# New issue orders for a chunked recurrence on five engines, and the first tile of the gated layer ahead of its second group of weights

### Which function is being tuned?

```python
# 1: recurrence over 768 steps, batch 4, heads 8, state 40 x 40 per head
for t in range(S):
    y[:, :, t] = einsum('bhd,bhde->bhe', rt, state)
    Sa = einsum('bhde,bhe->bhd', state, at)
    state_decay = state * wt[:, :, None, :] - einsum('bhd,bhe->bhde', Sa, bt)
    state = state_decay + einsum('bhd,bhe->bhde', vt, kt)
# 2: gated layer, 3072 tokens x 320, width 1536
gate = 1.0 / (1.0 + exp(-(x @ w_gate)));  x = (gate * (x @ w_val)) @ w_out
# 3: max layer, width 768
h = maximum(maximum(x @ w1, x @ w2), x @ w3);  out = h @ w_out
```

### What does the change do?

1. `TURN`, `LEAD`: new orders on PE, DVE, ACT and POOL. `TAIL` is a new table, written out pair by pair for all that is left from turn 9 on; the `head` steps stand in it.
2. Unit 3 of `lab` goes from POOL to ACT.
3. SP's first loads have a new order.
4. The last store of x goes from the recurrence's block to the head of the gated layer's block.
5. Gated layer: group 1's weights are split inside tile 0 of block 0 and no longer ahead of it, and a sigmoid on two elements is put ahead of tile 0 (which brings the load of ACT's table there).

```diff
 "DVE": """
-    mask_a.0 mask_a.1 scan.0 mask_a.2 mask_a.3 mask_a.4 mask_a.5 scale_y.2 lab.0 first.0 first.1 mask_r.0 mask_r.1 head.0
-    scan.1 decay.0 mask_r.2 scale_y.0 head.2 mask_r.3 head.1 next.0 scale_a.0 scale_kb.0 head.3 mask_r.4 mask_r.5 scale_y.1 next.1
-    scale_kb.1 next.2 inv.0
+    mask_a.0 mask_a.1 scan.0 mask_a.2 mask_a.3 scale_y.2 mask_a.4 mask_a.5 scan.1 lab.0 first.0 first.1 mask_r.0
+    mask_r.1 decay.0 mask_r.2 mask_r.3 scale_y.0 scale_a.0 next.0 mask_r.4 mask_r.5 scale_y.1 next.1 scale_kb.0
+    next.2 scale_kb.1 inv.0
...
+TAIL_FROM = 9
+TAIL = {
+    "PE": """
+    ty.7.2 vt.8.0 vx.9.0 vx.9.1 vt.8.1 vx.9.2 gr.8.0 t1.9.0 ts.9.0 gr.8.1 low.9.0 t1.9.1 gr.8.2 ts.9.1 y.8.0 t1.9.2
+    t2.9.0 low.9.1 ty.8.0 vt.8.2 gr.8.3 inc.9.0 gr.8.4 vt.9.0 gr.8.5 low.9.2 t2.9.1 y.8.1 ts.9.2 t2.9.2 ty.8.1
...
+    gr.10.4 y.10.1 gr.10.5 ts.11.2 ty.10.1 t2.11.1 low.11.2 vt.11.0 y.10.2 vt.11.1 gr.11.0 gr.11.1 ty.10.2 t2.11.2
+    gr.11.2 y.11.0 gr.11.3 ty.11.0 vt.11.2 y.11.1 gr.11.4 ty.11.1 gr.11.5 y.11.2 ty.11.2
...
-LAB_ACT = (5,)
+LAB_ACT = (3, 5)
...
             load_w(1)
+            load_w(2)
             load_kb(1)
             load_a(1)
-            load_w(2)
-            load_rm(0, 0)
+            load_r(1)
+            load_a(2)
             load_kb(2)
             load_w(3)
             load_v(0)
-            load_a(2)
+            load_a(3)
+            load_kb(3)
+            load_a(4)
             load_v(1)
-            load_kb(3)
+            load_v(2)
+            load_rm(0, 0)
+            load_kb(4)
             load_rm(0, 1)
             load_w(4)
...
-                if 2 <= k:
+                if 2 <= k < PAIRS + 1:
                     store(k - 2, 2)
...
+            sp.dma_start(inputs.last_store[0], inputs.last_store[1]).then_inc(inputs.st_y[(PAIRS - 1) % 2], 16)
             for k in range(1, GROUPS):
...
                     nc.scalar.activation(gate[:, m % 2, :], p_gate[m % 2][:, :], ACT.Sigmoid).then_inc(gate_done, 1)
+                    if isinstance(i, int) and i == 0 and m == 0:
+                        weights_hi(1, (0,))
...
                     nc.scalar.activation(h_hi[:, m % 2, :], hid[:, m % 2, :], ACT.Copy).then_inc(hh_done, 1)
+                    if isinstance(i, int) and i == 0 and m == 0:
+                        weights_hi(1, (1, 2))
...
-            weights_hi(0)
-            weights_hi(1)
+            weights_hi(0, (1, 2))
+            nc.scalar.activation(fold[0:1, 0:2], lent[0:1, 0:2], ACT.Sigmoid)
             run_block(0, 0)
...
-            weights_lo(0)
-            weights_lo(1)
+            weights_lo(0, (1, 2))
```

More of the change, by code:

```diff
@@ new lines @@
+    scale_kb.2.1 lab.1.2 lab.1.4 scale_kb.3.0 lab.2.0 lab.2.1 lab.2.2 scale_kb.3.1 scale_a.3.0 lab.2.4 lab.3.0
+    lab.3.1 lab.3.2 lab.3.4 solve.2.0
+    """,
+}
+TAIL = {
+    "PE": """
+    ty.7.2 vt.8.0 vx.9.0 vx.9.1 vt.8.1 vx.9.2 gr.8.0 t1.9.0 ts.9.0 gr.8.1 low.9.0 t1.9.1 gr.8.2 ts.9.1 y.8.0 t1.9.2
+    t2.9.0 low.9.1 ty.8.0 vt.8.2 gr.8.3 inc.9.0 gr.8.4 vt.9.0 gr.8.5 low.9.2 t2.9.1 y.8.1 ts.9.2 t2.9.2 ty.8.1
+    vt.9.1 inc.9.1 y.8.2 vx.10.0 gr.9.0 ts.10.0 ty.8.2 inc.9.2 gr.9.1 vx.10.1 y.9.0 gr.9.2 vt.9.2 ty.9.0 t1.10.0
+    vx.10.2 t1.10.1 low.10.0 gr.9.3 ts.10.1 gr.9.4 t1.10.2 low.10.1 t2.10.0 y.9.1 inc.10.0 ts.10.2 t2.10.1 low.10.2
+    gr.9.5 vt.10.0 ty.9.1 inc.10.1 vx.11.0 t2.10.2 vx.11.1 y.9.2 t1.11.0 ts.11.0 gr.10.0 inc.10.2 vt.10.1 ty.9.2
+    gr.10.1 ts.11.1 vx.11.2 t1.11.1 low.11.0 y.10.0 gr.10.2 vt.10.2 gr.10.3 ty.10.0 t1.11.2 t2.11.0 low.11.1
+    gr.10.4 y.10.1 gr.10.5 ts.11.2 ty.10.1 t2.11.1 low.11.2 vt.11.0 y.10.2 vt.11.1 gr.11.0 gr.11.1 ty.10.2 t2.11.2
+    gr.11.2 y.11.0 gr.11.3 ty.11.0 vt.11.2 y.11.1 gr.11.4 ty.11.1 gr.11.5 y.11.2 ty.11.2
+    """,
+    "DVE": """
+    mask_r.8.0 mask_r.8.1 scale_y.7.2 mask_r.8.2 mask_r.8.3 next.9.0 scale_y.8.0 mask_r.8.4 mask_r.8.5 scale_y.8.1
+    next.9.1 scale_y.8.2 next.9.2 mask_r.9.0 mask_r.9.1 inv.10.0 mask_r.9.2 mask_r.9.3 scale_y.9.0 mask_r.9.4
+    next.10.0 next.10.1 scale_y.9.1 mask_r.9.5 next.10.2 scale_y.9.2 mask_r.10.0 mask_r.10.1 mask_r.10.2
+    mask_r.10.3 scale_y.10.0 mask_r.10.4 mask_r.10.5 scale_y.10.1 mask_r.11.0 mask_r.11.1 head.0.0 scale_y.10.2 mask_r.11.2
+    mask_r.11.3 head.0.1 scale_y.11.0 head.0.2 head.0.3 mask_r.11.4 scale_y.11.1 mask_r.11.5 scale_y.11.2
+    """,
+    "ACT": """
+    dm.9.0 dm.9.1 vu.8.0 b.9.0 b.9.1 vu.8.1 u1.9.0 state.9.0 low.9.0 b.9.2 u1.9.1 state.9.1 y.8.0 u2.9.0 vu.8.2
+    u1.9.2 low.9.1 vu.9.0 low.9.2 u2.9.1 y.8.1 state.9.2 vu.9.1 dm.9.2 dm.10.0 y.8.2 u2.9.2 b.10.0 state.10.0
+    b.10.1 y.9.0 dm.10.1 u1.10.0 vu.9.2 b.10.2 low.10.0 u1.10.1 state.10.1 u2.10.0 low.10.1 y.9.1 u1.10.2
+    state.10.2 u2.10.1 low.10.2 dm.10.2 u2.10.2 b.11.0 b.11.1 vu.10.0 u1.11.0 y.9.2 state.11.0 vu.10.1 state.11.1
+    b.11.2 low.11.0 u1.11.1 y.10.0 vu.10.2 u2.11.0 low.11.1 u1.11.2 y.10.1 state.11.2 u2.11.1 vu.11.0 low.11.2
+    vu.11.1 y.10.2 u2.11.2 y.11.0 vu.11.2 head.0.0 y.11.1 y.11.2
+    """,
+    "POOL": """
@@ L110, in steps @@
         return
+    if turn >= TAIL_FROM:
+        if turn == TAIL_FROM:
+            for word in TAIL[engine].split():
+                name, k, x = word.split(".")
+                yield name, int(k), int(x)
+        return
     for word in TURN[engine].split():
         name, x = word.split(".")
-        if name == "head":
-            if turn == PAIRS:
-                yield name, 0, int(x)
-            continue
         k, x = turn + PAIR_OF[engine].get(name, 0), int(x)
@@ L1233, in weights_hi @@
                 for j, hi in enumerate((g_hi, v_hi)):
-                    if k == 0 and j == 0:
+                    if j not in which:
                         continue
@@ L1237, in weights_hi @@
                     nc.scalar.activation(hi[:, :, cols], inputs.raw_in(k, j), ACT.Copy).then_inc(wt_hi, 1)
+                if 2 not in which:
+                    return
                 act.wait_ge(ld_wt[at][2], loads)
```

65 lines of the change are left out of this document (34 added, 31 removed).

### Where does the old version spend its time?

How to read it: one execution, slowest core, us unless ns; L and a number is a source line. 1 busy time by engine, 2 the same in 40 slices (tenths; PEclk the granted TensorE clock), 3 DMA queues, 4 the chain that set the end, 5 groups by cost and what they waited for, 6 DMA issues and landing times. The chain is left out here.

```text
span 1063.8 us, 21591 instructions
## 1 busy us (share of the span) xinstructions
PE 1004.1 (94%) x8760; PEld 845.9 (80%) x8760; DVE 525.7 (49%) x844; ACT 417.7 (39%) x960; POOL 246.9 (23%) x397
## 2 busy tenths in 40 slices
PE   6658999999999988999999999999989999999998
PEld 4547888888887867888888888888868888888886
...
PEclk7655999999999999999999999999999999999999
...
GB/s 188 183 68 64 133 147 147 136 149 137 96 75 125 93 88 171 102 1 30 1 1 87 1 1 1 0 0 0 0 0 114 25 1 26 1 25 25 0 25 25
DMA packets 53248, 66.23 MB, mean 62 GB/s; under 512 B 19944, under 2 KB 40680, under 8 KB 53160
## 3 DMA queue, kind: packets, MB, share of 16 engines
...
...
## 5 line engine op out<-in xcount | busy, mean ns | idle before, releaser
L1319 DVE TENSOR_TENSOR hid<-gate,gbank 128x512 f32<-128x512 f32 x72 | 49.5, 687 | 199.1 <-ACT gate L1259 199.1
L1259 ACT ACTIVATE gate<-gbank 128x512 f32<-128x512 f32 x72 | 43.0, 598 | 224.3 <-PE gbank L1029 224.3
L1029 PE MATMUL mbank<-x_hi,w_hi 128*128 128x512 f32 x270 | 105.4, 390 | 0.0
L1029 PE MATMUL mbank<-x_hi,w_lo 128*128 128x512 f32 x270 | 105.1, 389 | 0.0
L1535 DVE TENSOR_TENSOR hid<-hid,mbank 128x512 f32<-128x512 f32 x72 | 49.5, 687 | 95.2 <-PE mbank L1029 92.1
L406 POOL TENSOR_TENSOR inv_step<-lab 128x150 f32<-128x150 f32 (+14 forms) x125 | 84.2, 673 | 36.6 <-DVE lab L414 27.2
L414 POOL TENSOR_TENSOR lab<-lab,inv_step 128x150 f32<-128x150 f32 (+14 forms) x125 | 86.2, 690 | 9.8
L1206 PE MATMUL gbank<-h_hi,o_hi 128*128 128x512 f32 x216 | 84.6, 391 | 4.2 <-DVE h_lo L1325 4.2
L1029 PE MATMUL gbank<-x_hi,g_hi 128*128 128x512 f32 x216 | 85.4, 395 | 1.9 <-PEq L166 1.9
L1029 PE MATMUL gbank<-x_hi,g_lo 128*128 128x512 f32 x216 | 85.0, 394 | 0.0
L1206 PE MATMUL gbank<-h_lo,o_hi 128*128 128x512 f32 x216 | 84.3, 390 | 0.0
...
## 6 DMA issues: line engine op xcount, KB each, us to landing
...
lent_x<-w_in SPq DMA_DIRECT2D x10, 742.5 KB, 6.9
...
```

The costliest lines, as they stand in the source:

```text
L1029: last = mm(out, w, x, start=n == 0, stop=n == len(seq) - 1)
L1259: nc.scalar.activation(gate[:, m % 2, :], p_gate[m % 2][:, :], ACT.Sigmoid).then_inc(gate_done, 1)
L1319: nc.vector.tensor_tensor(hid[:, m % 2, :], gate[:, m % 2, :], p_val[m % 2][:, :], op=ALU.mult).then_inc(hid_done, 1)
```

### What were the times without the change?

| what | us |
|---|---|
| three runs | 1065.67, 1066.7, 1068.16 |
| the profiled execution, its own time | 1065.62 |
| its span, first to last instruction | 1063.8 |
| PE busy, of the span | 1004.1 (94%) |
| DVE, ACT, POOL busy | 525.7, 417.7, 246.9 |
| lead-in (turn 0), by the first `vx` of pair 1 | 0 to 97.69 |
| turns 1 to 8 | 97.69 to 315.06 |
| turns 9 to 11, and what is left of the last two | 315.06 to 392.30 |
| gated and max layer | from 394.21 |

### Faster or slower?

The edit saved 1.2% of the run time.

The changed kernel took 1051.85, 1052.35, 1053.68 and 1057.98 us, median 1053.0, beside 1067.4 for the kernel before (1065.67 to 1068.6): ratio 0.9881, 95% interval 0.9856 to 0.9907. The profiled execution took 1053.68, its span is 1051.9. The forecast of 1052 was met, and the terms behind it were not: the lead-in's had the wrong sign, the last turns' came to a quarter, the gated layer's to more than was asked.

A forecast was written before the change was run, and what follows sets the result against it. Behind the lead-in PE's own work was the bound; the lead-in was POOL, then DVE, then PE and ACT latency. Terms -3.0 - 3.0 - 3.5 - 5.4 = -14.9 took 1065.62 to 1050.7, plus 1.1 for the median: 1052; range 1045 to 1062.

The forecast's parts named there:

- Gated start: Gated layer's start: PE's 3.17 us stall (-3.2), the slow clock phase behind it (-1.7) and the store (-0.5) go.
- The meeting: Change of blocks into the gated layer: the store moved out of the recurrence's block gains 0.5 us, 0.6 at most.
- The first slow phase: Gated layer's first 3.7 us at clock 0.54: going too wins another 1.7 us; bound -7.1, rival chance 0.10.
- Turns 1 to 8: Recurrence turns 1 to 8: 4.5 us of PE's idle goes, 1.6 comes back as a new wait; call it -3.
- a hold-up of `ga` by the late second scaling: Turn starts: DVE's second kb scaling, moved later, delays PE's ga by 0.2 us per turn, +1.6; as bound, rival chance 0.06.
- Last turns: Turn 9 to the recurrence's end: 2.5 us of idle gone plus 1.0 from fewer small-product groups, -3.5.
- the merged chain groups: Last turns on PE: five groups of small products to a pair instead of six, 1.0 us gained.
- Lead-in: Stretch before the turns (0 to 97.69 us): -2.5 up to the inverse, -0.5 behind it, -3.0 in all.
- the loads: Lead-in: w of pair 2 loaded first delays kb by up to 3.1 us, part given back; net cost 0.2 us.
- POOL's chain: Lead-in, POOL before the transpose: two lab units removed, two moved into idle, one scaling added; net -2.7 us.
- The inverse itself: Lead-in, 42.1 to 79.6 us: three POOL scalings still hold up DVE's steps, 1.44 us each as before; 0 change.
- Behind the inverse: Lead-in's end: kb.3.1 and kb.3.2 moved ahead of t1.0 and out of the later chain, -0.5 us.

The follow-up runs named there:

- e1: The kernel before with only the edits of the gated layer's start (split weights, early sigmoid, moved store): 1061.4 us, ratio 0.9955.
- e2: The changed kernel with kb and a of pair 1 loaded ahead of w of pair 2 again: 1057.4 us, ratio 0.9925.
- e3: The changed kernel with the gated layer's first loads (x, group 0's weights) issued behind the r_m load of pair 9, group 2: 1054.6 us, ratio 0.9889.
- e9: e4 with PE turning kb of pair 3, groups 1 and 2, later, among the first chain groups, ACT's copy likewise: 1051.3 us, ratio 0.9859.
- e6: The changed kernel with the old TURN table for all engines, unit 3 of lab staying on ACT: 1061.9 us, ratio 0.9952.
- e11: The kernel before with only the copy of unit 3 of lab moved from POOL to ACT: 1062.4 us, ratio 0.9959.
- e4: The changed kernel with both repairs, the edits of e2 and e3 together: 1051.5 us, ratio 0.9873; run again: 1050.2 us, ratio 0.9848.

### Why was the prediction right, and where it was not?

The number was met by luck as much as by working: terms missed in both directions, and the four runs behind 1053.0 were good ones.

- **Gated start, -5.4:** mechanism right, too small by 2.2 (-7.6 with the meeting). The stall of 3.17 and the second slow phase went as worked out (a wait of 0.2 to 1.3 us stays in four of the twelve profiles with the edit, by the DMA of group 1's weights). The meeting gave 0.95 (e1) for the store, forecast 0.5: the 0.58 us of issue is not all that stood between SP and the meeting, and no run shows what the rest is. The first slow phase went as well, which I had only as a bound and as a rival. e1 has this without the new order tables, so the denser last turns are not needed for it. The phase did come back in some profiles (e2, e3, e9).
- **Turns 1 to 8, -3.0:** right in size (-2.6), by another sum. The waits for `gr_m` fell; what I set against it, a hold-up of `ga` by the late second scaling, is nowhere in the trace (0, not +1.6), and the idle fell by less: 5.84 to 3.14 in turns 2 to 8, where 4.5 of 6.9 had been taken as gone for turns 1 to 8. e6 shows that the order does it; ACT's copy alone did 0.9 in e11.
- **Last turns, -3.5:** measured -0.8 to the last output (the other 1.0 of the stage's -1.8 is the meeting). The step as such was under-sized, and its yield was taken away by something I had not followed. `gr.9.4` stands several products earlier in `TAIL`, while SP's r_m load for it still stands behind the gated layer's first loads. I had looked at r_m's place in the turns only as to DVE and PE. e3 and e4 give the term as it is without that: 79.15 to 72.43, less 1.0 for the meeting, -5.7. PE's busy time fell by 3.75 us (71.36 to 67.61) where I had put 1.0 on the merged chain groups; the idle fell by 2.0 (5.9 to 3.9), near the 2.5 taken.
- **Lead-in, -3.0:** measured +0.7, the term that failed outright. The transpose was forecast 2.5 us earlier and came 1.9 later, and two steps account for these 4.4 us. The first is the loads, which I put at 0.2 against a bound of 3.1 for w's bytes. kb landed 3.3 us later than before, as the bound has it, and what was "given back" is not seen; e2 puts 1.7 us of it on the transpose. The second is POOL's chain, 2.7. I moved two units of `lab` into POOL's idle 9.82 us as if they cost nothing there, but they wait for DVE's masks until 16.92 and push the first scaling from 18.30 to 19.92 (e2): 1.6 us. The other six units took 7.49 us where my working left 11.09 - 4 x 1.14 = 6.5: 1.0 more. The wait for DVE's scales is 0.8, and the scalings gave back 0.4 (13.58 us for six, against 12.10 for five and 1.9). Less the 0.2 allowed for the loads, that adds up to 2.8. "The inverse itself: 0" was right: three long steps before and after (36.94 us, 37.52 before). "Behind the inverse -0.5" came as -0.6: -1.9 in the chain (17.90 to 15.98 us), with 1.3 more between the inverse's end and the chain's start at 82.39, where the turned kb now stand. So +1.9 - 0.6 + 1.3 - 1.9 = +0.7.

The sum -14.9 came to -11.9. Misses of +3.7, +2.7 and +0.4 (the turns) were set off by -2.2 at the gated layer and by -1.6 of clock luck at the max layer that no term had: that slow phase stands in nine of the fourteen profiles, behind the same 2.44 us of idle. The total was better than its parts.

The best kernel measured is the one with both repairs: 1050.9 over twelve runs, 7 us below the changed kernel's ten (some 5 us by the ratios to before beside them); e9, at 1051.3, is not to be told from it. Before's lead-in with `lab` 3 on ACT, the new turns, the new tail and the late gated loads together were not tried; by the windows (96.89 and 96.19) I estimate another 0.7 us.
